# Second product of layer one in token groups of 2, 4, 4, 4, 2, 2 tiles

**Profiler page.** How to read it: one execution, slowest core, us unless ns; L and a number is a source line. 1 busy time by engine, 2 the same in 40 slices (tenths; PEclk the granted TensorE clock), 3 DMA queues, 4 the chain that set the end, 5 groups by cost and what they waited for, 6 DMA issues and landing times.

```text
span 718.2 us, 12862 instructions
## 1 busy us (share of the span) xinstructions
PE 710.8 (99%) x4718; PEld 681.9 (95%) x4718; DVE 480.0 (67%) x848; ACT 410.8 (57%) x841; POOL 392.8 (55%) x400
## 2 busy tenths in 40 slices
PE   8999999999999999999999999999999999999998
PEld 7779999999999999999999999999999999999998
DVE  5987777767777777746976555555545699754650
ACT  6897777677776776664634343344433487245340
POOL 3785454544455455894839958769576947300000
PEclk9999999999999999999999999999999999999999
DMA  8834443443333323134224433414336765896822
GB/s 322 289 104 161 161 150 118 134 135 130 118 119 117 117 73 118 39 109 137 91 90 136 154 108 106 150 63 155 107 107 241 254 223 206 309 337 203 277 70 88
DMA packets 49207, 109.99 MB, mean 153 GB/s; under 512 B 3840, under 2 KB 30208, under 8 KB 49152
## 3 DMA queue, kind: packets, MB, share of 16 engines
q1 hardware_dynamic: 49152, 109.27, 44.2%
HBM read 75.04 MB, written 34.21 MB: 152 GB/s over the span
## 4 chain that ended last, share of the span: by engine, by line
PE 90%; POOL 4%; DMA 3%; DVE 1%; SPq 0%; issue 0%; ACT 0%; POOLq 0%
PE banks L648 30%; PE banks L809 18%; PE banks L634 15%; PE banks L607 14%; PE banks L593 4%; PE banks L620 2%; PE banks L578 2%; PE banks L569 2%; PE banks L570 2%; POOL w_lo L1573 2%; DMA w_raw<-in_wb 1%; POOL w_raw L1546 1%; PE banks L550 1%; DMA early<-in_early 1%; DMA early<-in_first 1%; POOL st_even L1585 1%
## 5 line engine op out<-in xcount | busy, mean ns | idle before, releaser
L648 PE MATMUL banks<-xs_hi,w_hi 128*128 128x384 f32 x504 | 169.6, 336 | 0.2 <-ACT g_sum L827 0.2
L648 PE MATMUL banks<-xs_hi,w_lo 128*128 128x384 f32 x504 | 169.3, 336 | 0.0
L648 PE MATMUL banks<-xs_lo,w_hi 128*128 128x384 f32 x504 | 169.1, 336 | 0.0
L648 PEld LDWEIGHTS banks<-xs_hi,w_hi 128*128 128x128 f32 x504 | 94.7, 188 | 1.0 <-ACT g_sum L827 0.5
L648 PEld LDWEIGHTS banks<-xs_lo,w_hi 128*128 128x128 f32 x504 | 94.7, 188 | 0.0
L648 PEld LDWEIGHTS banks<-xs_hi,w_lo 128*128 128x128 f32 x504 | 94.7, 188 | 0.0
L634 PE MATMUL banks<-lnt_hi,wout_hi 128*128 128x256 f32 (+1 forms) x288 | 85.5, 297 | 0.0
L809 PE MATMUL banks<-lot_hi,wo_hi 128*128 128x384 f32 x252 | 84.7, 336 | 0.0
L809 PE MATMUL banks<-lot_hi,wo_lo 128*128 128x384 f32 x252 | 84.5, 335 | 0.0
L809 PE MATMUL banks<-lot_lo,wo_hi 128*128 128x384 f32 x252 | 84.4, 335 | 0.0
L827 ACT ACTIVATE g_sum<-banks 128x384 f32<-128x384 f32 x84 | 41.1, 490 | 72.4 <-PE banks L648 56.6
(11 more groups left out here) (111 smaller groups left out, 1740.2 us busy)
## 6 DMA issues: line engine op xcount, KB each, us to landing
lot_raw<-unit_scratch SPq DMA_DIRECT2D x63, 384.0 KB, 4.7
qk_raw<-in_qk SPq DMA_DIRECT2D x28, 768.0 KB, 4.2
unit_scratch<-st_sums SPq DMA_DIRECT2D x18, 576.0 KB, 4.6
unit_scratch<-st_even SPq DMA_DIRECT2D x18, 384.0 KB, 2.5
unit_scratch<-st_odd SPq DMA_DIRECT2D x18, 384.0 KB, 3.2
w_raw<-in_wb SPq DMA_DIRECT2D x12, 512.0 KB, 4.3
v<-in_v SPq DMA_DIRECT2D x18, 256.0 KB, 2.7
x_scratch<-x_out SPq DMA_DIRECT2D x18, 256.0 KB, 2.7
```

What stands on the lines that cost most here:

```text
L648: last = mm(ps[n % 2], w_of[l][:, k * P:(k + 1) * P], x_of[r][:, k * HALF:(k + 1) * HALF], start=start and k == 0 and i == 0, stop=k == 1 ...
```

**Old kernel.**

| what | value |
|---|---|
| time, median of 3 (lowest to highest) | 720.95 us (720.25 to 721.52) |
| profiled execution, span | 718.2 us |
| granted TensorE clock, mean | 1.000 |
| PE busy | 710.8 us (99%) |
| PE weight loads busy | 681.9 us (95%) |
| DVE busy | 480.0 us (67%) |
| ACT busy | 410.8 us (57%) |
| POOL busy | 392.8 us (55%) |

**Computes.**

```python
# q, k, v: (4, 8, 576, 64); 2304 tokens after the heads are joined, width 512
scores = q @ k^T / 8 + bias[head, distance]        # keys 0 to 127 back only
x = softmax(scores) @ v                            # 2304 x 512
# layer one: w_in 512 x 1024, w_out 1024 x 512
h = x @ w_in
solu = h * softmax(h)
ln = (solu - mean(solu)) / sqrt(var(solu) + 1e-6) * g_ln
x2 = ln @ w_out                                    # the product that is changed
# layer two: w_gate, w_val 512 x 1536, w_out 1536 x 512
g = x2 @ w_gate
return (silu(g) * (x2 @ w_val)) @ w_out
```

**Modification.** The 18 tiles are grouped as 2, 4, 4, 4, 2, 2 instead of nine groups of 2, so a unit of a large group has 24 matmuls of 512 columns instead of 256. There are 24 units instead of 36. Units 0 to 11 are done one per step in steps 3 to 14 (chunks 0 to 3 before `hidden`, 4 and 5 between the two transposes of the tile, 6 and 7 at the end of the step); units 12 to 23 are done two per step in steps 15 to 20, as before. The larger `lnt` buffers use the place where the gate/value weights of layer two lay early, so the loads of those weights (`load_w(0)`, `load_w(1)`) move from step 4 to the end of step 16, and their sums and splits move from steps 15 to 17 into step 17. The loop over six of the steps is gone: all are written out. The order of DVE's own work in a step stays.

```diff
@@ -32,7 +32,10 @@
 DM, F1, F2 = 512, 1024, 1536
 TOK = B * SEQ
 TILES = TOK // P
-GROUPS = TILES // 2
+GROUP_TILES = (2, 4, 4, 4, 2, 2)
+GROUP_AT = tuple(sum(GROUP_TILES[:g]) for g in range(len(GROUP_TILES)))
+GROUPS = len(GROUP_TILES)
+FREED_BY = (0, 0, 1, 2, 3, 3)
 CM, C1 = DM // P, F1 // P
 WINDOW = 128
 MASKED = -1.0e9
...
@@ -41,6 +44,8 @@
 A_PIECES = 8
 OPEN = 3
 EARLY = OPEN + 1
+
+UNITS = ([[u] for u in range(12)] + [[u, u + 1] for u in range(12, 4 * GROUPS, 2)])
 
 
 C2 = F2 // P
...
@@ -125,7 +129,9 @@
         solu = at("solu", HID + 40960, [P, 2, F1])
 
         wout1 = [at(f"wout1_{part}", OUT1 + 16384 * i, [P, C1, DM], F32R) for i, part in enumerate(("hi", "lo"))]
-        lnt = [at(f"lnt_{part}", OUT1 + 32768 + 16384 * i, [P, 2, C1, 256], F32R) for i, part in enumerate(("hi", "lo"))]
+        LNT_AT = (OUT1 + 32768, W_AT0, OUT1 + 32768, W_AT0, OUT1 + 32768, OUT1 + 49152)
+        lnt = [[at(f"lnt_{part}{g}", LNT_AT[g] + 4096 * n * i, [P, C1, n * P], F32R) for g, n in enumerate(GROUP_TILES)]
+               for i, part in enumerate(("hi", "lo"))]
 
         const = at("const", CONST, [P, C_COLS])
         smalls = itertools.count(SMALL, 64)
...
@@ -260,9 +266,18 @@
 
             return banks[:, 6, :] if is_at(t, TILES - 1) and h else ps_ln
 
-        def x2_bank(f, spare):
-
-            return ps_x[:, 0:256] if spare and f % 2 == 0 else ps_x2[:, 0:256]
+        def x2_bank(u, spare):
+
+            return (ps_x if spare and u % 2 == 0 else ps_x2)[:, 0:GROUP_TILES[u // 4] * P]
+
+        def group_of(t):
+
+            g = max(g for g in range(GROUPS) if GROUP_AT[g] <= t)
+            return g, t - GROUP_AT[g]
+
+        def units(t):
+
+            return UNITS[t - OPEN]
 
         def win_lo(n):
 
...
@@ -277,17 +292,11 @@
 
             return dict(att=t + 1 < TILES, cur=t < TILES, prev=t <= TILES, ahead=t + look < TILES)
 
-        def run(eng, step, look, opening):
-
-            pairs = (TILES - look - 3) // 2
+        def run(step, look, opening):
+
             opening()
-            for t in range(OPEN, WRITTEN):
-                step(t, t % 2, (t - 3) // 2, **flags(t, look))
-            with eng.Fori((WRITTEN - 3) // 2, pairs) as j:
-                for s in range(2):
-                    step(2 * j + 3 + s, (3 + s) % 2, j, att=True, cur=True, prev=True, ahead=True)
-            for t in range(3 + 2 * pairs, TILES + 3):
-                step(t, t % 2, (t - 3) // 2, **flags(t, look))
+            for t in range(OPEN, TILES + 3):
+                step(t, t % 2, **flags(t, look))
 
         def wait_st_free(eng, n):
 
...
@@ -403,29 +413,29 @@
                 sp.dma_start(w_raw[c % W_BUFS][:, 0:4, :].rearrange("p s n -> p (s n)"),
                              wb_d[c]).then_inc(w_in[c % W_BUFS], 16)
 
-            def step(t, odd, gx, att, cur, prev, ahead):
+            def step(t, odd, att, cur, prev, ahead):
                 if cur and att:
                     load_v(t + 1, 1 - odd)
                 if ahead:
                     for g in range(2):
                         load_qk(t + 3, g)
-                if is_at(t, 4):
-                    sp.wait_ge(scores_ready, 2 * EARLY)
-                    load_w(0)
-                    sp.wait_ge(wout_done, A_PIECES - CM)
-                    load_w(1)
                 if is_at(t, TILES - 2):
                     sp.wait_ge(qk_done, qk_units(TILES - 1, 1))
                     load_x(0)
                 if is_at(t, TILES):
                     sp.wait_ge(h_ready, 2 * TILES)
                     load_x(1)
-                lot = 0 if odd else 1
-                sp.wait_ge(x2_copied, 4 * gx + 2 * lot + 2)
-                sp.dma_start(x2_d[:, 2 * lot:2 * lot + 2, ds(gx * 256, 256)],
-                             x2_out[:, lot, :, :]).then_inc(x2_sent[lot], 16)
-
-            run(sp, step, 3, opening)
+                for u in units(t):
+                    g = u // 4
+                    sp.wait_ge(x2_copied, u + 1)
+                    sp.dma_start(x2_d[:, u % 4, GROUP_AT[g] * P:(GROUP_AT[g] + GROUP_TILES[g]) * P],
+                                 x2_out[:, u % 2, 0:GROUP_TILES[g] * P]).then_inc(x2_sent[u % 2], 16)
+                if is_at(t, TILES - 2):
+                    sp.wait_ge(x2_ready, 16)
+                    load_w(0)
+                    load_w(1)
+
+            run(step, 3, opening)
 
             sp.wait_ge(x2_ready, 4 * GROUPS)
             load_w(2)
...
@@ -620,19 +630,19 @@
                     last = nc.tensor.transpose(ln_bank(t, h)[:, c * P:(c + 1) * P], solu[:, odd, at:at + P], ident)
                 last.then_inc(lnt_ready, 1)
 
-            def layer1_out(gx, f, chunks, spare):
-
-                ps = x2_bank(f, spare)
+            def layer1_out(u, chunks, spare):
+
+                ps, g, f = x2_bank(u, spare), u // 4, u % 4
                 if chunks[0] == 0:
-                    pe.wait_ge(lnt_done, 4 * gx + 4)
-                    if is_at(gx, 0) and f == 0:
+                    pe.wait_ge(lnt_done, 2 * (GROUP_AT[g] + GROUP_TILES[g]))
+                    if u == 0:
                         pe.wait_ge(wout_done, A_PIECES - CM)
 
-                    wait(pe, x2_copied, 4 * gx + f - spare)
+                    wait(pe, x2_copied, u - spare)
                 for c in chunks:
                     for n, (l, r) in enumerate(PASSES):
                         last = mm(ps, wout1[l][:, c, f * P:(f + 1) * P],
-                                  lnt[r][:, gx % 2, c, :], start=c == 0 and n == 0, stop=c == C1 - 1 and n == 2)
+                                  lnt[r][g][:, c, :], start=c == 0 and n == 0, stop=c == C1 - 1 and n == 2)
                 if chunks[-1] == C1 - 1:
                     last.then_inc(x2_ready, 1)
 
...
@@ -700,14 +710,14 @@
                     x_split(n, X_S1)
                 product(ps_a, n, W_T1, X_S1, False).then_inc(p5_ready, 1)
 
-            def step(t, odd, gx, att, cur, prev, ahead):
-                f = 0 if odd else 2
-                spare = isinstance(t, int) and t >= TILES
+            def step(t, odd, att, cur, prev, ahead):
+                spare = t >= TILES
+                first, last = units(t)[0], units(t)[-1]
                 if att:
                     qk_scores(t + 1, 0)
                 if cur:
                     attend(t, odd)
-                layer1_out(gx, f, range(0, 8), spare)
+                layer1_out(first, range(0, 8 if last > first else 4), spare)
                 if att:
                     qk_scores(t + 1, 1)
                 if cur:
...
@@ -721,12 +731,12 @@
                     transpose_ln(t - 1, 0, 1 - odd)
                 if is_at(t, TILES):
                     transpose_ln(t - 1, 1, 1 - odd)
-                layer1_out(gx, f + 1, range(0, 6), spare)
+                layer1_out(last, range(0 if last > first else 4, 6), spare)
                 if prev and not is_at(t, TILES):
                     transpose_ln(t - 1, 1, 1 - odd)
                 if att:
                     transpose_probs(t + 1, 1)
-                layer1_out(gx, f + 1, range(6, 8), spare)
+                layer1_out(last, range(6, 8), spare)
 
             def opening():
                 pe.wait_ge(warm_set, 1)
...
@@ -875,17 +885,19 @@
                 nc.scalar.activation(solu[:, odd, :], solu[:, odd, :], ACT.Identity, bias=shift[:, odd:odd + 1],
                                      scale=factor[:, odd:odd + 1]).then_inc(ln_ready, 1)
 
-            def ln_hi(t, h, odd, gl):
+            def ln_hi(t, h):
+                g, place = group_of(t)
                 act_e.wait_ge(lnt_ready, 2 * t + h + 1)
-                wait(act_e, x2_ready, 4 * gl - 4)
-                copy(lnt[0][:, gl % 2, 4 * h:4 * h + 4, odd * P:(odd + 1) * P],
+                if g == 1:
+                    act_e.wait_ge(wout_done, A_PIECES - CM)
+                wait(act_e, x2_ready, 4 * FREED_BY[g])
+                copy(lnt[0][g][:, 4 * h:4 * h + 4, place * P:(place + 1) * P],
                      ln_bank(t, h).rearrange("p (c n) -> p c n", c=4)).then_inc(lnt_hi, 1)
 
-            def copy_x2(gx, f, spare):
-                act_e.wait_ge(x2_ready, 4 * gx + f + 1)
-                if f % 2 == 0:
-                    wait(act_e, x2_sent[f // 2], 16 * gx)
-                copy(x2_out[:, f // 2, f % 2, :], x2_bank(f, spare)).then_inc(x2_copied, 1)
+            def copy_x2(u, spare):
+                act_e.wait_ge(x2_ready, u + 1)
+                wait(act_e, x2_sent[u % 2], 16 * (u // 2))
+                copy(x2_out[:, u % 2, 0:GROUP_TILES[u // 4] * P], x2_bank(u, spare)).then_inc(x2_copied, 1)
 
             def piece(n):
 
...
@@ -970,7 +982,10 @@
                 if is_at(t, TILES + 2):
                     for slot in X_ORDER[1][3:5]:
                         xs_hi_part(1, slot)
-                copy_x2(gx, f, spare)
+                if last > first:
+                    copy_x2(first, spare)
+                if is_at(t, TILES - 1):
+                    w_hi_part(0, 0)
                 if is_at(t, TILES):
```

(61 more changed lines are left out.)

**Outcome.**

| | before | after |
|---|---|---|
| time, median (lowest to highest) | 720.68 us (719.61 to 721.52, 5 runs) | 732.58 us (731.73 to 734.37, 5 runs) |
| span of the profiled execution | 718.2 us | 731.0 us |
| PE busy | 710.8 us | 713.1 us |
| matmuls | 4718 | 4430 |

The account below looks back on a forecast made before the run. TensorE, 99% busy, was taken to bound the kernel where the change acts. 720.95 - 3.4 (columns) + 5.2 + 5.8 (waits) + 1 (late weights) = 729.5 us, taken as 728.0 us for unseen slack, range 721.5 to 733.0.

Parts of the forecast that it names:

- The column saving: Three large groups of the second product: 576 narrow matmuls become 288 wide ones, each saving 0.012 us, 3.4 us less.
- The wait in steps 7 to 14: Before the second transpose, six wide matmuls leave TensorE waiting for VectorE about 0.65 us in each of eight steps: 5.2 us more.
- The wait in steps 3 to 6: Before the second transpose, six narrow matmuls leave TensorE waiting 1.3 to 1.6 us in each of four steps: 5.8 us more.
- The late weights: Between the end of step 16 and period 0: later weights arrive in time, with about 1 us of delay through ScalarE.
- The last step: End of the sum: 729.5 us taken down to 728 because unseen slack may soften the waits.
- The strongest case against it: In the shorter steps VectorE works earlier, the bank is free in time, and the column saving stands alone: 717.5 us.

**Why the prediction was right in its direction, and 4.6 us too low.**

The prediction was 728.0 us, the kernel took 732.58 us, where it had taken 720.68 us before: slower, as forecast, by 11.9 us and not by 7.

**Main cause.** A second product done as one unit per step leaves TensorE too little work to cover the other engines inside each step of 3 to 14, and the work taken out there is paid again in steps 15 and 16, where TensorE has all of it to do. TensorE set the pace before and waits after: the profile shows it idle for 10.5 us ahead of the second transpose of a normalised tile, for VectorE to make the low part out of the bank of the first, where it had not been idle at all. Counted from start to start of the two transposes, less TensorE's work between them, these waits are 12.1 us (6.5 in steps 3 to 6, 5.6 in steps 7 to 14) of the 12.8 us by which the spans differ. With the order of the matmuls alone changed in the kernel before (12 of the 18 between the two transposes moved ahead of the first product, nothing wide, nothing less), the time rose by 19.8 us, from 720.3 to 740.1; with twice as many matmuls put between the transposes of the changed kernel, it fell from 732.6 to 725.0 us.

**The column saving was about half of what was priced.** The prediction priced a wide matmul by the first product's 512 columns, 0.228 us, and got 3.4 us. In the second product it takes 0.2336 us, and the saving is 1.8 us. Between two prices so close, 0.006 us in each of 288 decides, and the kernel before has no wide matmul of this product to read the price from. The Trainium skill ("Perfetto Trace Analysis", Optimizing Tensor Performance) says that larger matmuls are more efficient when possible. The trace agrees, by 2.6% of the 0.2398 us of two narrow ones, which is all that there was to win.

**The wait in steps 7 to 14 was right, in mechanism and nearly in size.** The prediction said that six wide matmuls (1.37 us) would stand where 18 narrow ones (2.16 us) had, that VectorE's work up to the low part has no slack, and that TensorE would wait 0.65 us in each of eight steps, 5.2 us. The second transpose starts 2.60 us after the first, before and after, of which the first transpose and the six matmuls fill 1.84 us: a wait of 0.76 us in seven of the steps, and of 0.27 us in step 8, where the next tile opens a sequence and VectorE has one operation less ahead of the low part; 5.6 us in all. With 12 wide matmuls there the waits were gone, and the stretch from step 7 to step 14 was 1.2 us shorter than before the change. What was left unsaid is that no single operation of VectorE is to blame: with the low part made before the unfolding of the next tile's probabilities, the second transpose came earlier, and the transpose of the probabilities behind it waited instead, 7.1 us in all; the time was 735.4 us.

**The wait in steps 3 to 6 was right in place, and its size in part by luck.** The prediction put 5.8 us there, as the same wait for the bank with only 0.72 us of matmuls in it. The waits came to 6.5 us: 1.44 us in each of steps 4 to 6, as priced, and 2.17 us in step 3. But the bank is not what holds a step of 4 to 6 up. A step has 14.1 us of TensorE's work left there (17.0 us less 24 narrow matmuls, 2.9); with the wait for the bank that makes 15.56 us, and the round through all engines happens to take as long, 15.57 us: scores, split, attention output, statistics, GpSimd's reciprocal root, ScalarE's normalisation and exponentials, VectorE's maximum, unfolding and low part, transposes. With twelve matmuls in place of six between the transposes the bank alone would have given 14.8 us, and the step stayed at 15.5 us. With twelve useless matmuls on top, 5.8 us in the four steps, the stretch took 62.86 us where it had taken 62.85. So the prediction, which had no place for this round, got its number right in steps 4 to 6 by coincidence, and moving the matmuls did not win these waits back. That the round is the cause is read from the chain of waits and from these two runs; which link of it could be shortened was not tried.

**One term was missing: the clock.** In step 3 the wait was 2.17 us (2.02 us in the profile's idle times), and after it the granted clock was 0.50 (the 1.2 GHz level) for about 3 us. From the next transpose of the probabilities to the attention product it took 3.73 us; in the kernel with 12 matmuls between the transposes, whose idle time in step 3 was 1.30 us and whose clock stayed at 1.00, the same instructions took 2.21 us. That is 1.5 us; with the 6.5 us of waits it makes the 8.0 us that the steps from 3 to 7 lost against TensorE's own work.

**The late weights were right.** The prediction allowed 1 us. The loads, sums and splits moved alone, in the kernel before, cost 0.65 us (720.94 against 720.29).

**The last step was wrong.** The sum as written came to 729.5 us and was taken down to 728 for slack not seen. No such slack showed: the waits came out 1.1 us larger than their two terms (6.5 and 5.6 us against 5.8 and 5.2), the saving 1.6 us smaller, and the clock was left out. In spans: 1.8 us saved by columns, 8.0 us lost in steps 3 to 7, 4.8 us in steps 7 to 14, 1.2 us from there to period 0 (among it the wait of step 14, 0.76 us), 0.6 us elsewhere: 12.8 us.

**The strongest case against it,** that VectorE would be done earlier in shorter steps, fails on what the trace shows: VectorE's queue is tied to the end of the first product (in step 7 its row maximum starts within 0.05 us of it), and in the short steps 4 to 6 it can come later still (3.29 us from one transpose to the other with 12 matmuls between them), since the exponentials ahead of it come at the end of the round.

**What to carry to other kernels.**

When an engine is 99% busy, its order still holds work that covers other engines' turnarounds; before work is taken from a place, compare what is left between the two ends of each such turnaround (here 1.84 or 1.16 us with the transpose, against 2.60 us), and the work of a whole step with the round through all engines (14.1 against 15.6 us). Work that is saved in some steps and added in others counts only where the engine is the bound in both. The Trainium skill ("Perfetto Trace Analysis", Optimizing Tensor Performance) advises rotating independent groups through different PSUM banks so that the evacuation overlaps the next group; no run here gave the second transpose a bank of its own in steps 3 to 14, and the run in which VectorE made the low part first shows that the next wait stands right behind this one.

**What the hardware showed that I had not expected.**

The price of 512 columns was not the same in two places of one kernel at full clock: 0.228 us in the first product, 0.2336 us in the second. Why was not looked into. A single wait shown as 2.02 us was followed by about 3 us at the lower clock, and so was one of 1.60 us in the same step of the run with VectorE's order changed; a wait of 1.30 us in that step was not, nor were those of 1.29 us in the steps after it.
